# Bucket mask carried by DMA as twelve bit rows, negated scores clamped by VectorE, and whole-number routing in a fused attention and expert kernel

## What was changed

Scores are negated: k is scaled by -SCALE. From head 1 on there is no pattern product. The sign bits of q and k (each in two forms, minus 0 or minus 1) are written by VectorE to `bit_k`, ScalarE makes `bit_q` as -BIG times it, and eight transfers per head by the SyncE queue put twelve rows of each into rows 64 to 75 of k_a and q_a. The first score product adds BIG times the number of bits that differ. VectorE takes the minimum of each score and BIG/2, writes it to `exps` in SBUF, and accumulates the row minimum in the same instruction; ScalarE takes the exponential from SBUF in place. The next score tile waits for VectorE (`s_mx`), no longer for ScalarE (`s_ex`). Head 0 keeps the pattern product. Loads of q, k, v and the stores of rows move behind the mask's transfers in the SyncE queue.

In the routing, padded counts and tile numbers come from a bit mask on whole numbers and from scans; `at_row` and `place` are float32r in place of bfloat16, with one part in place of two; the gate has two float32r parts in place of three bfloat16 ones; the first slot's turned rows are copied by two engines.

```diff
+            def place_bits(g):                      # SyncE
+                sp.wait_ge(s_sgn, g + 1)
+                for i in range(4):
+                    sp.dma_start(k_a[D:KEYED, g % 3, i * QUART:(i + 1) * QUART].bitcast(F32),
+                                 bit_k[i * BIT_K + BIT_ROWS:i * BIT_K + 2 * BIT_ROWS, :].bitcast(F32)).then_inc(s_mask, 16)
+                sp.wait_ge(s_big, g)
+                for i in range(4):
+                    sp.dma_start(q_a[D:KEYED, g % 3, i * QUART:(i + 1) * QUART].bitcast(F32),
+                                 bit_q[i * BIT_K:i * BIT_K + BIT_ROWS, :].bitcast(F32)).then_inc(s_mask, 16)
             def load_head(g):
+                if g >= 3:
+                    place_bits(g - 2)
                 if g >= 2:
+                    load_v(g - 2)
                     sp.wait_ge(s_bits, g - 1)
...
-                if g >= 2:
-                    load_v(g - 1)
...
+            def big_bits(g):                        # ScalarE
+                act.wait_ge(s_sgn, g + 1)
+                if g >= 2:
+                    act.wait_ge(s_mask, 128 * (g - 1))
+                act.activation(bit_q[:, :], bit_k[:, :].bitcast(F32), ACT.Copy, scale=-BIG).then_inc(s_big, 1)
...
             def exp_rows(m):
-                if m >= 4:
-                    act.wait_ge(s_pt, 2 * (m - 3))
-                act.activation(exps[:, m % 4, :].rearrange("p (h n) -> p h n", h=2), score_pair[m % 2][:, :, 0:HALF],
-                               ACT.Exp, bias=nmax[:, g % 2, qt:qt + 1],
+                act.activation(exps[:, m % 4, :], exps[:, m % 4, :], ACT.Exp, scale=-1.0, bias=nmax[:, g % 2, qt:qt + 1],
                                accum_out=den[:, u % 4, qt:qt + 1]).then_inc(s_ex, 1)
...
-            def row_max(m):                         # VectorE
+            def least(m):
                 dve.wait_ge(s_sc, m + 1)
-                dve.tensor_reduce(nmax[:, g % 2, qt:qt + 1], score_pair[m % 2][:, :, 0:HALF], AX.XY, ALU.max,
-                                  negate=True).then_inc(s_mx, 1)
+                if m >= 4:
+                    dve.wait_ge(s_pt, 2 * (m - 3))
+                dve.tensor_scalar(exps[:, m % 4, :].rearrange("p (h n) -> p h n", h=2), score_pair[m % 2][:, :, 0:HALF],
+                                  BIG / 2, None, ALU.min, ALU.min,
+                                  accum_out=nmax[:, g % 2, qt:qt + 1]).then_inc(s_mx, 1)
...
             def sign(g):
+                    if g >= 2:
+                        dve.wait_ge(s_mask, 128 * (g - 1))
+                        dve.wait_ge(s_big, g - 1)
+                    dve.tensor_scalar(bit_k[:, :], bank_a[:, 0:QUART], 0.0, side, ALU.is_gt,
+                                      ALU.subtract).then_inc(s_sgn, 1)
...
             def scores(m):                          # TensorE
-                pe.wait_ge(s_mq, 2 * g + 2)
-                pe.wait_ge(s_mk, 2 * g + 2)
+                    pe.wait_ge(s_mask, 128 * g)
...
                 if m >= 2:
-                    pe.wait_ge(s_ex, m - 1)
+                    pe.wait_ge(s_mx, m - 1)
                 for a, b, first in ((q_a, k_a, True), (q_b, k_b, False)):
+                    rows = slice(0, KEYED if first and g >= 1 else P)
...
-                if g < HEADS and part == 1:
-                    code(g, 1)
...
-                if g < HEADS and part == 0:
-                    code(g, 0)
...
+            then(dve.tensor_scalar(c_up[:, :], rank[:, TILES, :], 1.0, float(P - 1), ALU.max, ALU.add))
+            then(dve.tensor_scalar(c_full[:, :], c_up[:, :], TILE_BITS, None, ALU.bitwise_and))
+            then(dve.tensor_tensor_scan(s_cum[:, 1:E + 1], cc("ones")[:, 0:E], c_full[:, :], 0.0, ALU.mult, ALU.add))
...
+            then(dve.tensor_scalar(r_tile[:, :], r_at[:, :], TILE_BITS, None, ALU.bitwise_and))
+            then(dve.tensor_tensor(r_low[:, :], r_at[:, :], r_tile[:, :], ALU.subtract))
+            dve.tensor_tensor(in_slot[:, :, :], r_tile[:, :].unsqueeze(2).broadcast_to([P, TILES, COLS]),
+                              cc("starts").rearrange("p (t s) -> p t s", t=TILES), ALU.is_equal).then_inc(s_in, 1)
...
-                mm = pe.matmul(ring[1][:, 0:2 * SLOTS], at_row[:, t, :], place[:, t, :, :].rearrange("p i s -> p (i s)"),
-                               start=t == 0, stop=t == TILES - 1)
+                mm = pe.matmul(ring[1][:, 0:COLS], at_row[:, t, :], place[:, t, :], start=t == 0, stop=t == TILES - 1)
+                if t % AT == AT - 1 and t < TILES - 1:
+                    pe.matmul(pair_s[:, 0, 0:P], w_part[:, 0, 1, 0:P], w_part[:, 0, 0, 0:P], start=True, stop=True)
```

More of the change, by code:

```diff
@@ L60 @@
 AT = 4
-WARM = (10, 18, 14, 3)
+WARM = (10, 14, 16, 3)
+ACT_TILES = 8
 YW = DM + 1
 ROOM = 496
-GP = 3
+GP = 2
+COLS = SLOTS + SLOTS % 2
+TILE_BITS = 0xF80
 GROUPS = 3 * (HEADS + 2)
@@ L72 @@
 BIT_K = 32
+BIT_ROWS = 2 * NBITS
+KEYED = 64 + BIT_ROWS
 BT = 3
@@ L111, in constants @@
         for quart in range(4):
-            a, to = quart * BIT_K + x * NBITS, quart % 2 * BUCKETS
+            a, to = quart * BIT_K + 2 * x * NBITS, quart % 2 * BUCKETS
             pattern[a:a + NBITS, x, to:to + BUCKETS] = 2.0 * bits - 1.0
     put("pattern", pattern.reshape(P, 2 * P))
+    for quart in range(4):
+        a = quart * BIT_K + NBITS
+        put("side", 1.0, slice(a, a + 2 * NBITS))
     put("popcount", np.tile(bits.sum(0), 2)[:, None])
-    put("minus_pop", -np.tile(bits.sum(0), 2)[:, None])
     put("unmatched", np.tile(BIG * (1.0 - bits.sum(0)), 2)[:, None])
     put("rev", np.tile(E - np.arange(E), TILES))
[L119 to L124, removed]
+    put("slot", P * np.repeat(np.arange(SLOTS), E - 1))
+    put("starts", np.tile(P * np.arange(COLS), TILES))
     put("iota", np.arange(P))
@@ L204, in program @@
             tab_f = sb("tab_f", [P, 2 * SLOTS + E])
[L205 to L209, removed]
+            in_slot = sb("in_slot", [P, TILES, COLS])
+            place = sb("place", [P, TILES, COLS], F32R)
+            at_row = sb("at_row", [P, TILES, P], F32R)
             part_row = sb("part_row", [P, SLOTS], U32)
@@ L278, in program @@
         ident = first[:, 0:P]
-        popcount, unmatched, minus_pop = (first[:, P + i:P + i + 1] for i in range(3))
-        code_bank = lambda g, c: bank_b if c and g <= 1 else bank_a
+        popcount, unmatched, side = (first[:, P + i:P + i + 1] for i in range(3))
+        code_bank = lambda c: bank_b if c else bank_a
         s_id, s_cst, s_proj, s_wg = sem("s_id"), sem("s_cst"), sem("s_proj"), sem("s_wg")
@@ L295, in program @@
         s_code = sem("s_code")
+        s_big = sem("s_big")
+        s_mask = sem("s_mask")
+        s_minus = sem("s_minus")
         s_twice = sem("s_twice")
@@ L449, in _ @@
                     sp.dma_start(chunk_dst(0, g - 3), chunk_source(0, g - 3)).then_inc(s_wld[g - 3], 16)
-            load_v(HEADS - 1)
-            for u in range(HEADS - 6, UNITS):
+            for g in (HEADS - 2, HEADS - 1):
+                place_bits(g)
+                load_v(g)
+                store_rows(g - 4)
+            for u in range(HEADS - 4, UNITS):
                 store_rows(u)
@@ L752, in _ @@
                     copy_t0(m_e + 1)
-                if g < HEADS and part == 1:
-                    mask_odd(g, 1)
+                if g < HEADS and part == 0:
+                    big_bits(g)
                 if g >= 2 and part == 1:
@@ L766, in _ @@
             act.wait_ge(s_in, 1)
-            act.activation(place[:, :, 0, :], in_slot[:, :, :], ACT.Copy, scale=cc("row")[:, 0:1]).then_inc(s_place, 1)
+            for t in range(ACT_TILES):
+                act.activation(place[:, t, :], in_slot[:, t, :], ACT.Copy, scale=cc("row")[:, t:t + 1]).then_inc(s_pa, 1)
+            act.wait_ge(s_xt, 1)
+            act.activation(xs_t[:, 0, 0:2 * P], ring[0][:, 0:2 * P], ACT.Copy).then_inc(s_xta, 1)
             ends = {}
@@ L916, in _ @@
                     copy_t1(m_e - 1)
-                if g < HEADS and part == 1:
-                    mask_even(g, 0)
                 if m_s < J * HEADS:
-                    row_max(m_s)
-                    row_max(m_s + 1)
+                    least(m_s)
+                    least(m_s + 1)
                 if 0 <= m_e < J * HEADS:
@@ L927, in _ @@
                     high(g + 1, part)
-                if g < HEADS and part == 1:
-                    mask_even(g, 1)
                 if n == 9:
@@ L940, in _ @@
             then(dve.memset(onehot[:, TILES, :], 0.0))
+            then(dve.memset(s_cum[:, 0:1], 0.0))
             dve.wait_ge(s_inv, UNITS)
@@ L978, in _ @@
-            then(dve.tensor_tensor(up, n_tile[:, :].unsqueeze(1).broadcast_to([P, E, E]),
-                                   cc("before").rearrange("p (e f) -> p e f", e=E), ALU.mult))
-            then(dve.tensor_reduce(s_beg[:, :], up, AX.X, ALU.add))
-            then(dve.scalar_tensor_tensor(r_b[:, :, :], s_beg[:, :].unsqueeze(1).broadcast_to([P, TILES, E]),
```

(53 more changed lines are left out.)

185 lines of the change are left out of this document (97 added, 88 removed).

## The computation

```python
# q, k, v: (2, 8, 768, 64); proj: (64, 6); 16 heads
q_bits = (q @ proj > 0); k_bits = (k @ proj > 0)          # six bits each: 64 buckets
mask = q_bucket[:, :, :, None] == k_bucket[:, :, None, :]
scores = np.where(mask, D ** -0.5 * (q @ k.T), -1e9)
attn = softmax(scores); x = attn @ v                      # -> (1536, 512) rows
# experts: each row goes to the expert with the largest logit (8 experts, 512 -> 1024 -> 512)
out[m] = gate_w[m] * sigmoid(x @ w_output_gate)[m, e] * (relu(x[m] @ w1[e]) @ w2[e])
# last: h = x @ w_in; g = elu(h); out = g @ w_out         # 512 -> 2048 -> 512
```

## Where the time went without the edit

| | |
|---|---|
| median of three executions | 777.61 us |
| the profiled execution, own time | 777.62 us |
| its span | 775.8 us |
| granted TensorE clock, mean | 0.998 of full speed |
| TensorE matmul busy | 758.7 us (98%) |
| VectorE busy | 447.2 us (58%) |
| ScalarE busy | 353.9 us (46%) |
| GpSimd busy | 369.9 us (48%) |

### One profiled run, no edit

How to read it: one execution, slowest core, us unless ns; L and a number is a source line. 1 busy time by engine, 2 the same in 40 slices (tenths; PEclk the granted TensorE clock), 3 DMA queues, 4 the chain that set the end, 5 groups by cost and what they waited for, 6 DMA issues and landing times.

```text
span 775.8 us, 12483 instructions
## 1 busy us (share of the span) xinstructions
PE 758.7 (98%) x4302; PEld 633.4 (82%) x4302; DVE 447.2 (58%) x783; ACT 353.9 (46%) x661; POOL 369.9 (48%) x254
## 2 busy tenths in 40 slices
PE   7799999999999899999999999999999999999997
PEld 6677777777776688888888888898899889989985
DVE  7988778788764754544445454579237216514710
ACT  6677677777775134322443230167036106403710
POOL 4855655877840699778877890234210120000000
PEclk9999999999999999999999999999999999999999
DMA  5422332121100578556755530430110010000000
GB/s 143 118 83 71 105 98 72 51 71 48 35 22 20 180 266 269 202 178 214 245 175 203 194 123 14 177 123 0 34 49 1 27 55 1 1 28 14 1 14 27
DMA packets 39754, 72.79 MB, mean 94 GB/s; under 512 B 18768, under 2 KB 21072, under 8 KB 39696
## 3 DMA queue, kind: packets, MB, share of 16 engines
q1 hardware_dynamic: 26800, 29.19, 12.4%
q10 hardware_dynamic: 9456, 31.53, 12.3%
q0 software_dynamic: 3440, 11.28, 4.5%
HBM read 60.70 MB, written 11.28 MB: 93 GB/s over the span
## 4 chain that ended last, share of the span: by engine, by line
PE 60%; issue 28%; DVE 6%; POOL 2%; ACT 2%; DMA 1%; POOLq 0%; SPq 0%; DVEq 0%
PE pair_s L1397 13%; PE pair_t L1412 13%; PE pair_u L1216 8%; PE bank_b L1231 8%; PE pair_s L1205 4%; PE pair_t L1205 4%; PE pair_u L1376 2%; PE bank_b L1253 1%; DVE nmax L853 1%; POOL out L601 1%; PE pair_s L1449 1%; DVE g_lo L1151 1%; PE bank_a L1175 1%; POOL y_raw L595 1%; DVE exps_t L876 1%
## 5 line engine op out<-in xcount | busy, mean ns | idle before, releaser
L476 POOL TENSOR_TENSOR w_part<-w_raw,w_part 128x1024 fp32r<-128x1024 f32 x80 | 190.3, 2407 | 56.6 <-ACT w_part L702 56.4
L702 ACT ACTIVATE w_part<-w_raw 128x1024 fp32r<-128x1024 f32 x72 | 73.9, 1054 | 133.9 <-PE pair_t L1412 102.6
L1499 PE MATMUL pair_t<-w_part,g_hi 128*128 128x512 f32 x384 | 119.0, 391 | 0.3 <-POOL w_part L476 0.3
L601 POOL DMA_INDIRECT out<-o_sb,token x12 | 11.7, 973 | 208.6 <-DVE o_sb L1121 208.6
L1397 PE MATMUL pair_s<-w_part,xs_t 128*128 x456 | 108.7, 394 | 0.3 <-DVE xs_t L1029 0.3
L1412 PE MATMUL pair_t<-w_part,hid_t 128*128 x456 | 109.0, 394 | 0.0
L1397 PEld LDWEIGHTS pair_s<-w_part,xs_t 128*128 128x128 f32 x456 | 84.3, 188 | 17.6 <-issue 0.8
L1412 PEld LDWEIGHTS pair_t<-w_part,hid_t 128*128 128x128 f32 x456 | 84.4, 189 | 16.8
L798 ACT ACTIVATE elu<-elu 128x384 f32<-128x384 f32 x64 | 33.6, 525 | 122.9 <-DVE elu L1141 122.7
L1216 PEld LDWEIGHTS pair_u<-first,exps 128*128 128x128 f32 x564 | 64.3, 140 | 27.2 <-ACT exps L643 17.3
L1216 PE MATMUL pair_u<-first,exps 128*128 128x128 f32 x564 | 81.0, 277 | 4.6 <-DVE exps_t L876 3.1
(11 more groups left out here) (211 smaller groups left out, 1169.4 us busy)
## 6 DMA issues: line engine op xcount, KB each, us to landing
w_raw<-in_moe_w ACTq DMA_DIRECT2D x48, 512.0 KB, 6.0
w_raw<-in_moe_w SPq DMA_DIRECT2D x16, 512.0 KB, 5.2
ys_sorted<-ys SPq DMA_DIRECT2D x19, 256.5 KB, 4.3
w_raw<-in_moe_w_in ACTq DMA_DIRECT2D x8, 512.0 KB, 5.5
raw<-in_q SPq DMA_DIRECT2D x16, 192.0 KB, 3.2
raw<-in_k SPq DMA_DIRECT2D x16, 192.0 KB, 3.4
v_nat<-in_v SPq DMA_DIRECT2D x16, 192.0 KB, 2.5
x_rows<-rows_sb SPq DMA_DIRECT2D x32, 96.0 KB, 2.7
```

The lines of the kernel that those rows point to most:

```text
L476: pool.tensor_tensor(chunk_of(w_part, n, 1, c), w_raw[n % 2][c][:, :], chunk_of(w_part, n, 0, c).bitcast(F32), ALU.subtract).then_inc(s_wl ...
L702: act.activation(chunk_of(w_part, n, 0, c), w_raw[n % 2][c][:, :], ACT.Copy).then_inc(s_whi, 1)
L1499: mm = pe.matmul(pair_t[:, t % 2, :], gp[:, f, j * P:(j + 1) * P], w_out_p[:, wp, f, :], start=f == 0 and m == 0, stop=f == FT - 1 and m == 2)
```

## Measured

The edit saved 0.6% of the run time.

The kernel with the change took 773.33 us (median of five, 772.46 to 775.59) against 777.61 us before: a ratio of 0.994 with a 95% interval of 0.9917 to 0.9962. Measured again on another chip it took 773.39 us (median of seven, 770.91 to 777.15) against 777.58 us, 0.9945 (0.9925 to 0.9965). It is faster by 4.3 us, less than half of the 9.5 us that were forecast.

A forecast was written before the change was run, and what follows sets the result against it. TensorE was taken to set the time where the change acts. 777.6 - 9.8 (code product) - 0.5 (routing) + 0.8 (waits in the shorter head) = 768.1 us; predicted 768 us, range 764 to 774.

The forecast's parts named there:

- What bounds attention: Attention, 45 to 240 us: TensorE busy 194.93 of 195 us, so only what leaves its stream can shorten this stage.
- The worth of the removed product: TensorE, heads 1 to 15: 60 code matmuls leave, priced at 60/44 x 7.2 = 9.8 us saved.
- The bound of 76 rows: First score product on TensorE: bounding it to 76 rows changes no count of columns, so it was given nothing.
- VectorE's clamped write: VectorE in attention: about the 957 ns of the old reduction, perhaps 0.1 to 0.2 us more for its second result.
- The feared 1.3 us: Clamped write at 1.3 us instead of 0.95, 96 times: 34 us more on VectorE, time near 784 us; slower overall given 0.06.
- The transfers: SyncE queue: eight new ones a head, about 0.5 us each to issue, 4 us, landing in near 2.5 us, before scores.
- Routing: Chain from first comparison to gather: a few steps go, single-precision weights and a dummy product come, gates product lengthens; net gain 0.5 us.
- The start-up: Start of the kernel: about even, ScalarE's release no longer needed but the first masks now wait for a transfer.
- Waits in the shorter head: Attention heads: 0.8 us added to the time for waits that surface once the head is shorter.

## Review

### Why the prediction was wrong

Forecast was a fall of 9.5 us, nearly all of it from the code product, the four matmuls a head that multiplied the sign bits by the bucket patterns: 60 of them leave, priced at 164 ns each. Measured was 4.3 us. The main cause of the measured time is that without those four matmuls a head was only 0.31 us shorter (twelve heads took 170.80 us in place of 174.50), 77 ns a matmul and not 164.

**What bounds attention: right.** TensorE was to set the time and did: 195.00 us busy of 195, with no wait from 45 to 235 us of the profiled kernel after.

**The worth of the removed product: the step that failed.** The forecast took the busy time of the group, 7.2 us for 44 matmuls, and scaled it to 60: 9.8 us. But each of these matmuls is 246 ns long in the profile and is overlapped by the one that follows: they stood in two pairs a head, each pair 0.33 us long, while its successor started 0.11 or 0.26 us after it. Busy time takes off the overlap within the group only, so 7.2 us was not what TensorE would save. With each of the four issued twice a head took 0.31 us more (14.55 to 14.86 us), and in the kernel after, without them, 0.31 us less (14.54 to 14.23 us): 77 to 78 ns a matmul, near 192 / 2.4 = 80 ns. With 24 of its 192 columns the product still cost 0.12 us a head. A kernel with the new attention and the old routing had the same 14.23 us and took 773.06 us, so the missing gain was not won in attention and lost in the routing.

15 heads x 0.31 us is 4.6 us. With that term and the other two as forecast the sum is 777.6 - 4.6 - 0.5 + 0.8 = 773.3 us, against 773.33 measured. That it closes is luck: the 0.8 us for waits in the shorter head was not found there, and in its place stand 1.2 us lost in the start-up and 0.4 us won at the end of attention, both below.

The Trainium skill has both numbers, on "TensorE: Matmul & The Clock Gate": by the section "Single matmul latency" a lone bfloat16 matmul takes (398 + N) / 2.4 ns at full clock, by "Back-to-back issue gap" one that follows another costs N / 2.4 + 2.5 ns. For 192 columns that is 246 and 82.5 ns, worked out from the page. This case's traces agree with the first (246 in the row) and come near the second (77 to 78 by the periods). The same section warns that in a stream with weight loads the gap is larger at few columns, 81 ns at 128; in this stream 192 columns cost less than that.

**The bound of 76 rows: right, by luck of the number.** Bounding the first score product to 76 rows was given nothing, since it changes no count of columns. Its matmuls took 383 ns before and after. With 64 rows in its place, between products of 128, each pair of matmuls took 0.55 us from start to start and not 0.35, and a head 2.0 us more. The same reason would have given 64 rows nothing either, and there it does not hold.

**VectorE's clamped write: right.** The write that takes the place of the maximum was to take about as long, with 0.1 to 0.2 us more for its second result. It took 958 ns, 83 ns for its accumulator, against 957 ns of the reduction. The feared 1.3 us did not come.

**The transfers: mis-sized, and harmless in a steady head.** Eight were to take 4 us of the SyncE queue; they took 3.12 + 3.64 us in one head, 0.85 us each in place of 0.5. With transfers for three heads alone the head period stayed 14.23 us. What they did use up was the slack of what stands behind them: ScalarE waited 7.5 us, in ten waits, for stores that had never made it wait, and in one execution 0.75 us of such a wait came through to TensorE. With the stores put ahead of the transfers these waits were gone; the median stayed (773.49 us).

**Routing: right in the sum.** Net 0.5 us was forecast. The chain got 1.09 us shorter (14.70 to 13.61 us) and the two slots behind it 0.62 us longer, 0.47 us net. The 0.62 us lies between the first and the second expert product: the gates product, 12 matmuls, took 1.41 us in single precision where it had taken 0.52 us, and with the next transposes it overran VectorE's relu. Split in two halves of six matmuls, the first ahead of the first expert product, it was hidden, and those slots took 20.58 us, as before the change (20.56).

**The start-up: "about even", and it was 0.57 us longer.** It dropped the code product of two heads, 0.62 us, so 1.2 us was lost elsewhere. The forecast had no term for TensorE's clock. In the profiled execution the granted clock was 0.87 and 0.71 in the stretches 24 to 28 and 28 to 32 us, where the kernel before showed 1.00; that is 4 x (0.13 + 0.29) = 1.7 us of full clock lost, or 3.4 us at half clock. It is not a matter of the change alone: a kernel with the old attention and the new routing had such a dip in its profile after the same waits as the kernel before (4.82 us in sum between 16 and 27 us), and reached its fourth projection 1.28 us late. But it is more frequent with the change: no execution of 12 had a mean clock of 0.998 or more, against 28 of 41 before, and in the kernel before the executions below 0.998 took 1.1 us longer in the median. With 40 small matmuls in TensorE's waits the clock stayed full in four of four executions and the fourth projection was 1.50 us earlier; so the waits have a part in the dip. They are not the whole account, since the same waits brought it in one trace and not in another. With the change they were longer, 5.7 us in sum against 4.8, which fits its higher frequency; that it is the cause was not tried. Nor did filling always help: together with VectorE's new order and the split gates product the clock was full in one execution of five, and the trace shows the dip later, behind a wait of 1.4 us for GpSimd.

**Waits in the shorter head: forecast 0.8 us, not found there.** TensorE had no wait between the fourth and the sixteenth projection, and the twelve heads took 14.22 to 14.29 us. The last part of attention lost 0.72 us where the product of one head gives 0.31. Of the other 0.41 us the timelines place 0.35: two places of the kernel before, between score products at 226.25 us and in transposes at 238.86 us, took 0.18 and 0.17 us more than elsewhere, and these are gone in the kernel after. Why was not tried.

### What to carry to other kernels

Price an instruction that is to leave a full engine by how much later its successor starts, from a timeline, and not by its group's busy time or by its mean: on TensorE a matmul of 192 columns was 246 ns long, 164 ns by the group, 92 ns by its successor's start, and worth 77 ns. When in doubt, issue it twice and read the period. What is moved onto a queue must be followed to everything behind it in that queue, since there the slack is used up first: here stores behind the new transfers held ScalarE for 7.5 us, which reached TensorE in single executions (0.75 us in one) and not the median.

### What the runs showed of the hardware

Between matmuls of 128 rows, one of 76 rows ran as one of 128 and one of 64 rows made both itself and its neighbour slower: 0.55 us a pair against 0.35 us. The Trainium skill, "TensorEngine Tiling (Array Packing)", section "Key Properties", says that a change of tiling mode drains the engine, and its section "Available Configurations" lists 64 rows as a mode of its own. The trace fits that: with 12 changes of row count a head, its 2.0 us are about 0.17 us a change, an estimate. That the drain is the cause was not tried by itself.

A short matmul costs more than its share of columns: 24 columns cost 30 ns in the stream, where 192 cost 77 ns. No other width was tried.
